# Three banks for the first pair's transposes, a direct copy of the last global rows, and an earlier first comparison of the second routing round

## The chip, the cores and the metric

The kernel runs on one core of one Trainium2 chip. The metric is device time in microseconds for one execution of the whole program; lower is better. The clock given for TensorE (PE) in the profile is the share of full speed that was granted: 1.00 is 2.4 GHz, 0.50 is 1.2 GHz.

## What is computed

Three stages follow each other; each needs all of the one before.

```python
# attention: 4 batches x 8 heads, 512 local + 32 global positions, head dim 64
out_g = softmax(scale * q_g @ [k_g, k_l].T) @ [v_g, v_l]                 # 32 global queries see everything
out_l = softmax([scale * q_l @ k_g.T, where(|i-j| <= 32, scale * q_l @ k_l.T, -1e9)]) @ [v_g, v_l]
x = concat([out_g, out_l]) as (2304 tokens, 512)
# routing: tokens go to 8 experts, 288 each, greedily from the largest logit down
logits = x @ w_gate                                                      # (2304, 8)
for idx in argsort(-logits.flatten()): assign token to expert if both are free
out[tokens of e] = relu(x[tokens of e] @ w1[e]) @ w2[e]
# second network, on all tokens: h = x @ w_in; g = P(h) / (Q(h) + 1e-6); out = g @ w_out
```

## The kernel before, in words

Each engine has a program of its own, and semaphores alone order them. SyncE (SP) issues most loads and stores from one queue, in program order; GpSimd (POOL) issues the large loads of `w_in` and `w_out` and the indexed gathers.

**Attention** walks over 16 pairs of heads. Of each pair TensorE transposes the keys, the queries and a small tile of global keys and queries (`turn` with `kind` 0, 1, 2), all three into the one PSUM bank `pX`; so each kind waits on `s_xe` until the one before it has been copied out. For the first pair ScalarE (ACT) copies the keys to `kT` (`keys`) and the queries to `qT` (`queries`), and VectorE (DVE) copies the globals (`globals_`). The scores need all three. The 32 global rows of a pair end in `og_sb`, from where SP stores them to `x_dram` (`send_global`); the local rows are stored from `o_sb`. VectorE and GpSimd have setup work of their own at the start (`routing_setup_dve`, which waits for GpSimd's `token`).

**The global rows' logits** close the attention. After the last `send_global` SP waits until all global rows lie in `x_dram`, loads them back as `xg` (four loads, one per batch), TensorE transposes `xg` in four blocks into `pX`, ScalarE copies them to `xT_tile`, and TensorE multiplies them with `wg_sb`. `s_lgdone` reaches 2 when VectorE has copied the result to `logit`: then the first routing round starts, and SP and POOL fetch `wout_lo` and `wout_hi`.

**Routing** is done in 8 rounds; each picks one full expert. A round begins on VectorE with `round_begin` and searches a threshold digit by digit: `compare` on VectorE writes `ge`, `count_choices` on TensorE counts with it, `enough` and `any_enough` and `settle` finish the digit. Round 0 runs alone (`first_round_dve`); round e+1 is interleaved with the matmuls of expert e, at the units that `COUNT_AT` names (the first count at unit 2 of the loop body, that is before the third of the four blocks of `hidden(2)`). The beginning of round 1 and its first comparison stand in `experts_dve` ahead of the loop.

**Experts:** the gather brings the 288 rows of the expert (`xrow`, four indexed loads by POOL), TensorE transposes them, ScalarE and VectorE split them in high and low parts (`x_hi`, `x_lo`), the weights likewise (`w1_high`, `w1_low`). `hidden(j)` is 4 blocks of 3 matmuls of 272 columns. VectorE's part before the loop: `w1_low` of two pieces, `split_x` of four, `w1_low` of two, `split_h` of two, then the beginning of round 1.

Of the kernel before, what the change touches and what calls it, by code (L numbers as in the profile page):

```python
# [10 lines left out]
ALU = mybir.AluOpType  # L11
# [28 lines left out]
def routed_ffn(nc, q_l, k_l, v_l, q_g, k_g, v_g, w_gate, w1, w2, w_in, w_out, ra, rb, out):  # L40
# [5 lines left out]
    with ctx:  # L46
# [160 lines left out]
        s_xg = sem("s_xg")  # L207
        s_gxt = sem("s_gxt")
# [69 lines left out]
        def load_qk(sp, n, par):  # L278
            for dst, src in ((kn, k_l), (qn, q_l)):
# [29 lines left out]
        def attention_sp(sp):  # L309
            for n in range(2):  # L310
                load_qk(sp, n, n)
                if n == 0:
                    load_global(sp, 0)
                load_v(sp, n, n)
                if n == 0:
                    gates = w_gate.rearrange("(c p) e -> p c e", p=P)
                    sp.dma_start(wg_sb[:, :, :], gates).then_inc(s_wgate, 16)
                    for h in range(2):
                        rows = slice(h * D, (h + 1) * D)
                        sp.dma_start(wg2[rows, :, h * E:(h + 1) * E], gates[rows, :, :]).then_inc(s_wgate, 16)  # L320

# [6 lines left out]
            def body(n, m, par, last):  # L328
                if last == PAIRS:

                    sp.wait_ge(s_xp, 3 * n + 3)
                    sp.sem_inc(s_sp, 1)
                    load_qk(sp, n + 2, par)

                if not first(n):
                    send_global(n - 1, 1 - par)
                    if last != PAIRS - 1:
                        load_v(sp, n + 1, 1 - par)

                sp.wait_ge(s_o, n + 2)  # L340
                sp.sem_inc(s_sp, 1)
                if last == PAIRS and par == 0:
                    load_global(sp, m + 1)
                sp.dma_start(x_dram[bass.ds(S * (n // HP) + SG, SL), bass.ds(P * (n % HP), P)]
                             .rearrange("(i p) d -> p i d", p=P), o_sb[par][:, :, :]).then_inc(s_xst[par], 16)

            both_parities(sp, body)
            send_global(PAIRS - 1, 1)
            for par in range(2):
                sp.wait_ge(s_ogst[par], 16 * (PAIRS // 2) + 1)  # L350
            for b in range(B):
                sp.dma_start(xg[b * SG:(b + 1) * SG, :], x_dram[b * S:b * S + SG, :]).then_inc(s_xg, 16)

        def attention_pe(pe):
            def turn(par, kind, loaded, use, given):
# [9 lines left out]
                if kind < 2:  # L365
                    src = (kn, qn)[kind][par]
                    for i in range(NI):
                        last = nc.tensor.transpose(pX[:, i * P:(i + 1) * P], src[:, i, :], identf[:, :])  # L368
                else:
                    last = nc.tensor.transpose(pX[:, 0:P], kqgn[:, 2 * par:2 * par + 2, :], identf[:, :])  # L370
# [47 lines left out]
            for kind in range(3):  # L418
                turn(0, kind, 1, kind, 1)
# [64 lines left out]
            for c in range(HP):  # L484
                t = nc.tensor.transpose(pX[:, c * P:(c + 1) * P], xg[:, c * P:(c + 1) * P], identf[:, :])
            t.then_inc(s_gxt, 1)
# [3 lines left out]
            for c in range(HP):  # L490
                t = nc.tensor.matmul(pO[:, 0:E], xT_tile[:, c * P:(c + 1) * P], wg_sb[:, c, :], start=c == 0, stop=c == HP - 1)
# [10 lines left out]
        def attention_act(act):  # L502
# [29 lines left out]
            queries(0, 1)  # L532
# [24 lines left out]
            copy(xT_tile[:, :], pX[:, :]).then_inc(s_gxe, 1)  # L557

        def attention_dve(dve):
            copy = nc.vector.tensor_copy  # L560

            def globals_(par, use):
                dve.wait_ge(s_xp, use + 1)
                copy(kT[par][:, :, P:P + SG], pX[:, 0:SG].unsqueeze(1).to_broadcast([P, NI, SG]))
                nc.vector.tensor_scalar(qgT[par][0:D, 0, :], pX[0:D, SG:2 * SG], SCALE, None, ALU.mult)
                nc.vector.tensor_scalar(qgT[par][D:P, 1, :], pX[D:P, SG:2 * SG], SCALE, None, ALU.mult).then_inc(s_xe, 1)
# [22 lines left out]
            globals_(0, 2)  # L589
# [475 lines left out]
        def wout_lo_back(sp):  # L1065
            sp.wait_ge(s_lgdone, 2)
            sp.wait_ge(s_xst[0], 16 * (PAIRS // 2) + 1)
            sp.wait_ge(s_xst[1], 16 * (PAIRS // 2) + 1)
            sp.wait_ge(s_kept, 16 * NPART)
            sp.dma_start(wout_lo[:, :, :].rearrange("p c f -> p (c f)").bitcast(F32), wout_lo_dram[:, :]).then_inc(s_back, 16)  # L1070

        def split_pool(pool):
# [36 lines left out]
            pool.wait_ge(s_xst[1], 16 * (PAIRS // 2) + 1)  # L1109
            pool.dma_start(wout_hi[:, :, :], rows).then_inc(s_hi, 16)  # L1110
# [392 lines left out]
        def experts_dve(dve):  # L1503
# [10 lines left out]

            for n in range(2):
                w1_low(dve, n, 0)
# [8 lines left out]
            round_begin(dve, 1)  # L1525
            compare(dve, 1, 0)
# [183 lines left out]
        def _(sp):  # L1710
            sp.dma_start(coef[:, 0:4], ra.partition_broadcast(P)).then_inc(s_coef, 16)
            sp.dma_start(coef[:, 4:6], rb.partition_broadcast(P)).then_inc(s_coef, 16)
# [13 lines left out]
        def _(act):  # L1726
            act.preload_act_table_set("natural_log_exp_and_others")
# [32 lines left out]
```

## Time and profile before

| what | value |
|---|---|
| median of 3 runs | 979.16 us |
| lowest and highest run | 978.23 and 983.57 us |
| the profiled execution's own time | 978.41 us |
| its span, first to last instruction | 976.7 us |
| mean granted TensorE clock | 0.959 |

The profiled execution is 0.75 us faster than the median, and 1.7 us of it lie outside the span. Times in the rows count from the start of the span.

### The profile page before, as it was taken

What the parts mean: (1) busy time and instruction counts of PE and PEld (TensorE: products, weight loads), DVE (VectorE), ACT (ScalarE), POOL (GpSimd) and SP (SyncE); (2) the same over time, 40 slices, a digit from 0 to 9 for tenths busy, and PEclk for the clock granted to TensorE, in tenths of its full rate; (3) what the DMA queues carried; (4) which work ended last, traced back from release to release, by engine and by line L of the source; (5) the groups of instructions that cost most, each with busy time, mean ns of one, the idle gap of its engine ahead of it and who ended that gap; (6) DMA issues with size and microseconds to landing.
All of it is one profiled execution on the core that took longest, in us unless ns stands there. A gap on an engine that the chain in (4) does not pass through costs nothing.

```text
span 976.7 us, 22314 instructions
## 1 busy us (share of the span) xinstructions
PE 859.2 (88%) x7748; PEld 795.2 (81%) x7748; DVE 771.0 (79%) x2081; ACT 497.2 (51%) x1092; POOL 145.1 (15%) x150
## 2 busy tenths in 40 slices
PE   5898878973289999999999999999999999999994
PEld 3777666752278989998999899899989988999894
DVE  4666656656488988998898989889988988996683
ACT  3666646640234743672385257337634843772661
POOL 2234342000201011102010210201021010103001
PEclk9999989985599999999999999999999999999997
DMA  5789988429423002303200330231033012203000
GB/s 105 193 260 244 269 240 246 105 53 313 141 87 97 15 29 82 109 0 104 90 23 0 108 109 0 65 111 42 0 109 103 6 34 92 91 0 107 3 1 23
DMA packets 119086, 93.03 MB, mean 95 GB/s; under 512 B 77072, under 2 KB 101648, under 8 KB 117392
## 3 DMA queue, kind: packets, MB, share of 16 engines
q1 hardware_dynamic: 101824, 58.51, 21.2%
q0 software_dynamic: 17232, 34.14, 11.5%
q8 instruction: 17, 0.28, 0.1%
q14 instruction: 13, 0.11, 0.0%
HBM read 79.47 MB, written 13.11 MB: 95 GB/s over the span
## 4 chain that ended last, share of the span: by engine, by line
PE 58%; DVE 20%; issue 8%; DMA 5%; SPq 4%; ACT 3%; POOL 1%; DVEq 1%; ACTq 0%; POOLq 0%
PE pS L1280 11%; PE pS L1282 9%; PE pS L1281 9%; PE pT L1280 3%; PE pT L1281 3%; PE pT L1282 3%; PE pO L1013 2%; DMA vedge<-in_v_g 2%; PE pS L376 2%; DVE g_lo L1550 2%; DMA qn<-in_q_l 2%; SPq L282 2%; DVE ge L879 1%; PE pX L368 1%; PE pO L396 1%
## 5 line engine op out<-in xcount | busy, mean ns | idle before, releaser
L1280 PE MATMUL pS<-x_hi,win_hi 128*128 128x272 f32 x512 | 150.0, 293 | 3.7 <-DVE x_lo L1545 3.0
L1282 PE MATMUL pS<-x_hi,win_lo 128*128 128x272 f32 x512 | 148.2, 290 | 0.0
L1281 PE MATMUL pS<-x_lo,win_hi 128*128 128x272 f32 x512 | 147.6, 288 | 0.0
L1698 POOL DMA_INDIRECT out<-orow,number x32 | 44.8, 1401 | 384.6 <-DVE orow L1662 334.3
L1280 PEld LDWEIGHTS pS<-x_hi,win_hi 128*128 128x128 f32 x512 | 96.4, 188 | 6.1 <-DVE x_lo L1545 4.5
L1281 PEld LDWEIGHTS pS<-x_lo,win_hi 128*128 128x128 f32 x512 | 96.4, 188 | 0.0
L1282 PEld LDWEIGHTS pS<-x_hi,win_lo 128*128 128x128 f32 x512 | 96.3, 188 | 0.0
L1280 PE MATMUL pT<-g_hi,wout_hi 128*128 128x272 f32 x256 | 75.9, 296 | 15.9 <-DVE g_lo L1550 15.9
L1280 PE MATMUL pS<-x_hi,w_hi 128*128 128x272 f32 x256 | 81.5, 318 | 0.6 <-DVE w_lo L1216 0.6
L1280 PE MATMUL pS<-h_hi,w_hi 128*128 128x272 f32 x256 | 78.3, 306 | 0.6 <-DVE w_lo L1536 0.6
L1424 ACT ACTIVATE h_hi<-pS 128x272 fp32r<-128x272 f32 x64 | 25.4, 397 | 104.7 <-PE pS L1282 104.5
L1282 PE MATMUL pS<-x_hi,w_lo 128*128 128x272 f32 x256 | 75.3, 294 | 0.0
L1281 PE MATMUL pS<-x_lo,w_hi 128*128 128x272 f32 x256 | 75.2, 294 | 0.0
L1673 POOL DMA_INDIRECT xrow<-x_rows,number_next x32 | 38.2, 1194 | 243.2 <-DVE number_next L986 206.8
L1281 PE MATMUL pT<-g_lo,wout_hi 128*128 128x272 f32 x256 | 74.3, 290 | 0.0
L1282 PE MATMUL pT<-g_hi,wout_lo 128*128 128x272 f32 x256 | 74.3, 290 | 0.0
L1282 PE MATMUL pS<-h_hi,w_lo 128*128 128x272 f32 x256 | 73.8, 288 | 0.0
L1281 PE MATMUL pS<-h_lo,w_hi 128*128 128x272 f32 x256 | 73.7, 288 | 0.0
L527 ACT ACTIVATE prob<-pS,negmax 128x224 f32<-128x224 f32 x128 | 55.5, 445 | 35.0 <-DVE negmax L578 35.0
L1459 ACT ACTIVATE den<-pS 128x544 f32<-128x544 f32 x64 | 39.5, 618 | 57.5 <-PE pS L1282 57.5
L1470 ACT ACTIVATE g_hi<-num 128x544 fp32r<-128x544 f32 x64 | 42.2, 660 | 44.0 <-DVE num L1573 43.4
L578 DVE CUSTOM_DVE_ANT_0 pS<-pS,mask 128x224 f32<-128x224 f32 x128 | 46.3, 421 | 23.1 <-PE pS L376 23.0
(251 smaller groups left out, 2630.1 us busy)
## 6 DMA issues: line engine op xcount, KB each, us to landing
w_raw<-in_moe_w SPq DMA_DIRECT2D x64, 512.0 KB, 5.2
kn<-in_k_l SPq DMA_DIRECT2D x32, 128.0 KB, 2.7
qn<-in_q_l SPq DMA_DIRECT2D x32, 128.0 KB, 3.1
vn<-in_v_l SPq DMA_DIRECT2D x16, 256.0 KB, 3.0
x_rows<-o_sb SPq DMA_DIRECT2D x16, 256.0 KB, 3.5
stage<-in_moe_w_in POOLq DMA_DIRECT2D x4, 1024.0 KB, 5.4
win_hi<-in_moe_w_in POOLq DMA_DIRECT2D x4, 1024.0 KB, 8.3
stage<-in_moe_w_out POOLq DMA_DIRECT2D x4, 1024.0 KB, 9.4
```

What stands on the lines that cost most here:

```text
L282: sp.dma_start(dst[par][:, :, h * D:(h + 1) * D], row.rearrange("(i p) d -> p i d", p=P))\
L376: last = nc.tensor.matmul(score(i, h), qT[par][rows, i * P:(i + 1) * P], kT[par][rows, i, :], start=True, stop=True)
L527: e = nc.scalar.activation(prob[:, i, h, :], score(i, h), ACT.Exp, scale=-1.0, bias=negmax[par][:, c:c + 1], accum_out=rowsum[par][:, c:c ...
L578: e = nc.vector.tensor_tensor_reduce(out=part, in0=part, in1=mask[:, i, :], scale=-1.0, scalar=-FULL, op0=ALU.add, op1=ALU.min, accum_out= ...
L1280: nc.tensor.matmul(dst, hi, x_hi, start=start, stop=False)
L1281: nc.tensor.matmul(dst, hi, x_lo, start=False, stop=False)
L1282: return nc.tensor.matmul(dst, lo, x_hi, start=False, stop=stop)
L1424: nc.scalar.activation(h_hi[:, j, :], bank("h", j)[:, 0:CAP], ACT.Relu).then_inc(s_hh, 1)
L1459: nc.scalar.activation(den[i][:, :, :], h, ACT.Square)
L1470: nc.scalar.activation(g_hi[k % 2][:, :, :], num[k % 2][:, :, :], ACT.Copy).then_inc(s_gh, 1)
L1673: nc.gpsimd.indirect_dma_start(xrow[:, s, :], None, x_dram, bass.IndirectOffsetOnAxis(number_next[:, s:s + 1].bitcast(U32), 0))\
L1698: nc.gpsimd.indirect_dma_start(out, bass.IndirectOffsetOnAxis(number[:, s:s + 1].bitcast(U32), 0), orow[s][:, :], None).then_inc(s_send, 16)
```

## The change

Loads: SP's first loads are the keys; the queries of the first pair are issued from ScalarE's queue, as ScalarE's first instructions; the two small loads of `coef` go behind the second pair's loads. The first pair's three transposes go to `pX`, `pO` and `pT[1]` without waiting for each other; the queries are copied out by VectorE instead of ScalarE. Global rows: `xg` is loaded from `x_dram` during the last pair, all but the last pair's 32 x 128 block, which two DMAs bring from `og_sb` to `xg` directly, ahead of its store to `x_dram`; the last block is transposed to `pT[0]` and copied out by itself. The waits for the stores move to the loads of `wout_lo` and `wout_hi`. Routing: `round_begin` and `compare` of round 1 stand first in VectorE's part of the experts.

```diff
         def attention_sp(sp):
             for n in range(2):
-                load_qk(sp, n, n)
                 if n == 0:
+                    load_qk(sp, 0, 0, ((kn, k_l),))
                     load_global(sp, 0)
+                else:
+                    load_qk(sp, n, n)
...
+            sp.dma_start(coef[:, 0:4], ra.partition_broadcast(P)).then_inc(s_coef, 16)
+            sp.dma_start(coef[:, 4:6], rb.partition_broadcast(P)).then_inc(s_coef, 16)
...
+                if last == PAIRS - 1:
+                    sp.wait_ge(s_ogst[0], 16 * (PAIRS // 2) + 1)
+                    for b in range(B):
+                        cols = DM if b < B - 1 else DM - P
+                        sp.dma_start(xg[b * SG:(b + 1) * SG, 0:cols], x_dram[b * S:b * S + SG, 0:cols]).then_inc(s_xg, 16)
                 sp.wait_ge(s_o, n + 2)
...
+            sp.wait_ge(s_og, PAIRS + 1)
+            for h in range(2):
+                sp.dma_start(xg[(B - 1) * SG:B * SG, DM - P + h * D:DM - P + (h + 1) * D], og_sb[1][h * SG:(h + 1) * SG, :])\
+                    .then_inc(s_xglast, 16)
             send_global(PAIRS - 1, 1)
-            for par in range(2):
-                sp.wait_ge(s_ogst[par], 16 * (PAIRS // 2) + 1)
-            for b in range(B):
-                sp.dma_start(xg[b * SG:(b + 1) * SG, :], x_dram[b * S:b * S + SG, :]).then_inc(s_xg, 16)
...
             for kind in range(3):
-                turn(0, kind, 1, kind, 1)
+                turn(0, kind, 1, 0, 1, (pX, pO, pT[1])[kind])
...
             for c in range(HP):
-                t = nc.tensor.transpose(pX[:, c * P:(c + 1) * P], xg[:, c * P:(c + 1) * P], identf[:, :])
-            t.then_inc(s_gxt, 1)
+                if c == HP - 1:
+                    pe.wait_ge(s_xglast, 32)
+                home = pX[:, c * P:(c + 1) * P] if c < HP - 1 else pT[0][:, 0:P]
+                t = nc.tensor.transpose(home, xg[:, c * P:(c + 1) * P], identf[:, :])
+                if c >= HP - 2:
+                    t.then_inc(s_gxt, 1)
             pe.wait_ge(s_gxe, 1)
...
             for c in range(HP):
+                if c == HP - 1:
+                    pe.wait_ge(s_gxe, 2)
                 t = nc.tensor.matmul(pO[:, 0:E], xT_tile[:, c * P:(c + 1) * P], wg_sb[:, c, :], start=c == 0, stop=c == HP - 1)
...
             keys(0, 0)
-            queries(0, 1)
...
-            copy(xT_tile[:, :], pX[:, :]).then_inc(s_gxe, 1)
+            copy(xT_tile[:, 0:DM - P], pX[:, 0:DM - P]).then_inc(s_gxe, 1)
+            act.wait_ge(s_gxt, 2)
+            copy(xT_tile[:, DM - P:DM], pT[0][:, 0:P]).then_inc(s_gxe, 1)
...
-            globals_(0, 2)
+            dve.wait_ge(s_xp, 2)
+            nc.vector.tensor_scalar(qT[0][:, :], pO[:, :], SCALE, None, ALU.mult).then_inc(s_xe, 1)
+            globals_(0, 2, pT[1])
...
+            round_begin(dve, 1)
+            compare(dve, 1, 0)
             for n in range(2):
                 w1_low(dve, n, 0)
...
-            round_begin(dve, 1)
-            compare(dve, 1, 0)
             w1_low(dve, 4, 0)
...
         @block.scalar
         def _(act):
+            load_qk(act, 0, 0, ((qn, q_l),))
             act.preload_act_table_set("natural_log_exp_and_others")
```

The start of SP's queue before (numbers behind a name tell two buffers of one kind apart: `kn_58` is the first pair's, `kn_59` the second's):

```order
L1711 DMA coef<-in_moe_a 128x4
L1712 DMA coef<-in_moe_b 128x2
L282 DMA kn_58<-in_k_l 128x4x64 x2
L282 DMA qn_56<-in_q_l 128x4x64 x2
L287 DMA kqgn<-in_k_g 32x4x64
```

and in the changed kernel:

```order
L283 DMA kn_58<-in_k_l 128x4x64 x2
L288 DMA kqgn<-in_k_g 32x4x64
L288 DMA kqgn<-in_q_g 32x4x64
L294 DMA vn_61<-in_v_l 128x8x64
L298 DMA vedge_63<-in_v_l 32x7x64
```

Two loads of `coef` and two of the queries no longer stand ahead of the loads of the globals, the values and the second pair.

SP's queue at the end of the attention, before (`og_sb_86` holds the global rows of pair 14, `og_sb_87` those of pair 15):

```order
L325 DMA x_rows<-og_sb_86 2x32x64
L344 DMA x_rows<-o_sb_85 128x4x128
L325 DMA x_rows<-og_sb_87 2x32x64
L352 DMA xg<-x_rows 32x512 x4
L1070 DMA wout_lo<-wout_low 128x8192
```

and in the changed kernel:

```order
L330 DMA x_rows<-og_sb_86 2x32x64
L349 DMA xg<-x_rows 32x512 x3
L349 DMA xg<-x_rows 32x384
L354 DMA x_rows<-o_sb_85 128x4x128
L360 DMA xg<-og_sb_87 32x64 x2
L330 DMA x_rows<-og_sb_87 2x32x64
L1091 DMA wout_lo<-wout_low 128x8192
```

The four loads of `xg` move ahead of the last pair's local rows, and two small ones from `og_sb` take the place behind which TensorE waits.

VectorE between the first round's list (`number_next`) and the loop over the experts, before:

```order
L986 TENSOR_TENSOR number_next<-whole 68x4
L1216 TENSOR_TENSOR w_lo_111<-w_raw_112,w_hi_110 128x512 x2
L1508 TENSOR_TENSOR x_lo<-pS,x_hi 128x272 x4
L1216 TENSOR_TENSOR w_lo_114<-w_raw_115,w_hi_113 128x512 x2
L1512 SCALAR_TENSOR_TENSOR h_lo<-pS,h_hi 128x272 x2
L845 TENSOR_TENSOR open_logit<-logit,closed 128x136
L847 TENSOR_REDUCE held<-owner 128x17
L849 TENSOR_REDUCE key<-open_logit 128x17
```

and in the changed kernel, from the end of the moved piece:

```order
L891 TENSOR_SCALAR y<-digit 128x17
L898 TENSOR_TENSOR ge<-y,kval 128x10x32
L898 TENSOR_TENSOR ge<-y,kval 128x8x32
L901 TENSOR_TENSOR z<-y,digit 128x17
L1239 TENSOR_TENSOR w_lo_111<-w_raw_112,w_hi_110 128x512 x2
L1531 TENSOR_TENSOR x_lo<-pS,x_hi 128x272 x4
L1239 TENSOR_TENSOR w_lo_114<-w_raw_115,w_hi_113 128x512 x2
L1535 SCALAR_TENSOR_TENSOR h_lo<-pS,h_hi 128x272 x2
L1239 TENSOR_TENSOR w_lo_117<-w_raw_118,w_hi_116 128x512
```

The whole beginning of round 1 with its comparison has moved from behind the last `h_lo` to ahead of the first `w_lo`.

## Rows read from the trace of the kernel before

**Rows 1.** The page: busy time of engines; shares of the chain that ended last.

```profile
PE 859.2 (88%) x7748; PEld 795.2 (81%) x7748; DVE 771.0 (79%) x2081; ACT 497.2 (51%) x1092; POOL 145.1 (15%) x150
...
PE 58%; DVE 20%; issue 8%; DMA 5%; SPq 4%; ACT 3%; POOL 1%; DVEq 1%; ACTq 0%; POOLq 0%
```

**Rows 2.** Timeline, start: start, length, engine, line, operation [idle before it <-what ended it].

```profile
0.82 0.39 SPq L1711 DMA_DIRECT2D coef<-in_moe_a  x1
...
1.74 0.98 SPq L282 DMA_DIRECT2D kn<-in_k_l  x2
...
2.76 1.07 SPq L282 DMA_DIRECT2D qn<-in_q_l  x2
...
7.50 1.08 PE L368 MATMUL pX<-identf,kn 128*128 128x128 f32 x4 [7.50 <-DMA qn<-in_q_l]
...
8.67 0.06 DVE L805 MEMSET whole<- 68x1 f32 x1
...
12.17 0.29 DVE L564 COPY kT<-pX 128x128 f32<-128x128 f32 x1 [3.44 <-PE pX L370]
...
12.81 1.86 PE L376 MATMUL pS<-kT,qT 64*128 64x224 f32 x8 [0.79 <-DVE qgT L566]
...
14.61 1.11 PE L368 MATMUL pX<-identf,kn 128*128 128x128 f32 x4
```

**Rows 3.** The chain in order of time, start: start, length, piece.

```profile
3.31 3.84 DMA qn<-in_q_l
```

**Rows 4.** Timeline, end of the attention.

```profile
207.00 0.53 SPq L325 DMA_DIRECT2D x_rows<-og_sb  x1
...
212.25 0.69 DVE L621 TENSOR_TENSOR o_sb<-pX,rowinv 128x512 f32<-128x512 f32 x1 [0.36 <-PE pX L472]
...
214.12 0.52 SPq L325 DMA_DIRECT2D x_rows<-og_sb  x1
216.17 1.75 SPq L352 DMA_DIRECT2D xg<-x_rows  x4
...
219.52 1.12 PE L485 MATMUL pX<-identf,xg 128*128 128x128 f32 x4 [5.82 <-DMA xg<-x_rows]
...
221.32 1.87 PE L491 MATMUL pO<-wg_sb,xT_tile 128*128 128x8 f32 x8 [0.69 <-ACT xT_tile L504]
223.23 0.17 DVE L642 COPY logit<-pO 128x8 f32<-128x8 f32 x1 [9.01 <-PE pO L491]
```

**Rows 5.** The chain, end of the attention.

```profile
214.12 1.98 DMA x_rows<-og_sb
...
217.49 1.98 DMA xg<-x_rows
```

**Rows 6.** Timeline, from the first round to the experts.

```profile
253.62 1.29 DVE L1216 TENSOR_TENSOR w_lo<-w_raw,w_hi 128x512 fp32r<-128x512 f32 x2 [0.88 <-ACT w_hi L1212]
...
263.42 2.04 PE L1286 MATMUL pS<-identf,xrow 68*128 68x68 f32 x16 [11.38 <-DMA xrow<-x_rows,number_next]
...
264.56 1.80 DVE L1508 TENSOR_TENSOR x_lo<-pS,x_hi 128x272 fp32r<-128x272 f32 x4 [9.65 <-ACT x_hi L1421]
...
271.18 0.29 DVE L845 TENSOR_TENSOR open_logit<-logit,closed 128x136 f32<-128x136 f32 x1
...
274.43 0.66 PE L1013 MATMUL pO<-ge,choice 128*8 128x32 bf16 x17 [3.32 <-DVE ge L879]
```

**Rows 7.** One line, all gathers: duration in ns, lowest/median/highest.

```profile
L1673 POOL DMA_INDIRECT xrow<-x_rows,number_next x32: 1101/1134/1472, 253.9 to 842.0; - x32
```

**Rows 8.** Stretches: busy time of each engine, granted clock, DMA share, GB/s.

```profile
277.00:278.00 1.00, 1.00 (x7) 1.00 (x6) 0.88 (x4) 0.00 (x0) 0.00 (x0) 0.50 0.00 0
```

**Rows 9.** The chain, one matmul of 272 columns at either clock.

```profile
276.57 0.23 PE pS L1281
...
430.10 0.13 PE pS L1280
```

**Rows 10.** The chain, middle of the attention: the longest wait for a load.

```profile
108.70 8.43 DMA vedge<-in_v_g
```

More of the change, by code:

```diff
@@ L207, in routed_ffn @@
         s_xg = sem("s_xg")
+        s_xglast = sem("s_xglast")
         s_gxt = sem("s_gxt")
@@ L276, in routed_ffn, with load_qk @@
         QKD, VD = 4, 5
-        def load_qk(sp, n, par):
-            for dst, src in ((kn, k_l), (qn, q_l)):
+        def load_qk(sp, n, par, which=((kn, k_l), (qn, q_l))):
+            for dst, src in which:
                 for h in range(2):
@@ L367, in turn @@
                     for i in range(NI):
-                        last = nc.tensor.transpose(pX[:, i * P:(i + 1) * P], src[:, i, :], identf[:, :])
+                        last = nc.tensor.transpose(home[:, i * P:(i + 1) * P], src[:, i, :], identf[:, :])
                 else:
-                    last = nc.tensor.transpose(pX[:, 0:P], kqgn[:, 2 * par:2 * par + 2, :], identf[:, :])
+                    last = nc.tensor.transpose(home[:, 0:P], kqgn[:, 2 * par:2 * par + 2, :], identf[:, :])
                 last.then_inc(s_xp, 1)
@@ L556, in attention_act, with globals_ @@
             act.wait_ge(s_gxt, 1)
-            copy(xT_tile[:, :], pX[:, :]).then_inc(s_gxe, 1)
+            copy(xT_tile[:, 0:DM - P], pX[:, 0:DM - P]).then_inc(s_gxe, 1)
+            act.wait_ge(s_gxt, 2)
+            copy(xT_tile[:, DM - P:DM], pT[0][:, 0:P]).then_inc(s_gxe, 1)
         def attention_dve(dve):
             copy = nc.vector.tensor_copy
-            def globals_(par, use):
+            def globals_(par, use, home=pX):
                 dve.wait_ge(s_xp, use + 1)
-                copy(kT[par][:, :, P:P + SG], pX[:, 0:SG].unsqueeze(1).to_broadcast([P, NI, SG]))
-                nc.vector.tensor_scalar(qgT[par][0:D, 0, :], pX[0:D, SG:2 * SG], SCALE, None, ALU.mult)
-                nc.vector.tensor_scalar(qgT[par][D:P, 1, :], pX[D:P, SG:2 * SG], SCALE, None, ALU.mult).then_inc(s_xe, 1)
+                copy(kT[par][:, :, P:P + SG], home[:, 0:SG].unsqueeze(1).to_broadcast([P, NI, SG]))
+                nc.vector.tensor_scalar(qgT[par][0:D, 0, :], home[0:D, SG:2 * SG], SCALE, None, ALU.mult)
+                nc.vector.tensor_scalar(qgT[par][D:P, 1, :], home[D:P, SG:2 * SG], SCALE, None, ALU.mult).then_inc(s_xe, 1)
             def probs(n, i):
@@ L1068, in wout_lo_back @@
             sp.wait_ge(s_xst[1], 16 * (PAIRS // 2) + 1)
+            for par in range(2):
+                sp.wait_ge(s_ogst[par], 16 * (PAIRS // 2) + 1)
             sp.wait_ge(s_kept, 16 * NPART)
@@ L1109, in split_pool @@
             pool.wait_ge(s_xst[1], 16 * (PAIRS // 2) + 1)
+            for par in range(2):
+                pool.wait_ge(s_ogst[par], 16 * (PAIRS // 2) + 1)
             pool.dma_start(wout_hi[:, :, :], rows).then_inc(s_hi, 16)
@@ L1710, in _ @@
         def _(sp):
-            sp.dma_start(coef[:, 0:4], ra.partition_broadcast(P)).then_inc(s_coef, 16)
-            sp.dma_start(coef[:, 4:6], rb.partition_broadcast(P)).then_inc(s_coef, 16)
             attention_sp(sp)
```

2 lines of the change are left out of this document (1 added, 1 removed).

## The prediction

> **What bounds the kernel now.** The page comes first [rows 1]: TensorE is busy 88% of the span and holds 58% of the chain that ended last. That is the average; the change touches only three short places where TensorE stands still, so each is read from the timeline and the chain of its own stretch. At the start, TensorE's first instruction waits 7.50 us for the queries' load, and the scores begin at 12.81 [rows 2]. At the end of the attention it waits 5.82 us for `xg`, and the logits are complete at 223.23 + 0.17 [rows 4]. On entering the experts it waits 3.32 us for `ge` [rows 6]. Each place is one thread of dependent steps with nothing beside it, so time won there is won for the whole kernel, unless something later gives it back.
>
> **The start.** What is removed: 0.92 us of `coef` issues ahead of the keys (0.82 to 1.74), 1.07 us of query issues on SP [rows 2], and the turns at one bank. Before, the last query load is issued at 3.31 and lands 3.84 later, at 7.15 [rows 3]; from there to the scores it takes 12.81 - 7.15 = 5.66 us: keys transposed, copied, queries transposed, copied, globals transposed, copied.
>
> Now both queues issue from 0.82. If the second query load starts half of 1.07 later, at 1.36, and again needs 3.84, it lands at 5.20; if only the `coef` time is won, at 7.15 - 0.92 = 6.23. TensorE starts 0.35 behind (7.50 against 7.15) and transposes four and four blocks without a pause, 1.08 each [rows 2]: queries are ready between 7.7 and 8.75. VectorE must copy them, and its own setup ends at 8.67 + 0.06 = 8.73 [rows 2]. So VectorE, not the load, decides over nearly the whole range: it begins at 8.75. Its copy of 128x512 from PSUM is not in the trace; the nearest row is another VectorE operation of 128x512 that reads PSUM, 0.69, and I take 0.67. The globals then need 12.81 - 12.17 = 0.64 to the scores [rows 2]. The scores begin at 8.75 + 0.67 + 0.64 = 10.06, **2.75 earlier**. ScalarE's copy of the keys runs beside VectorE's work; it waits for nothing else.
>
> What is late next: the second pair's loads. Before, its keys are transposed at 14.61, directly behind the scores (12.81 + 1.86 = 14.67), without waiting [rows 2]. SP reaches these loads 0.92 + 1.07 = 1.99 earlier, the scores end 2.75 earlier, so the loads may be late by anything from 0 to 0.76. I take 0.3, nearer to the end that shows no wait. `coef` is read only after the attention, so its new place costs nothing; if it did reach the chain, it would be the 0.92 again.
>
> Start: 2.75 - 0.3 = **2.45**. Lower bound: no load lands earlier at all (7.15 + 0.35 + 2 x 1.08 + 0.05 + 0.67 + 0.64 = 11.02), 1.8, less 0.76 = 1.0. Upper bound 2.8.
>
> **The global rows.** Before: `og_sb` is ready; its store is issued at 214.12 and takes 1.98; four loads are issued from 216.17, the last at 217.49, landing 1.98 later [rows 5], at 219.47; four transposes (1.12), a copy, eight matmuls (1.87), and the copy to `logit` begins at 223.23 [rows 4]. Now two DMAs are issued at 214.12; the second starts about 0.53 later, the length of the store's issue [rows 4], at 214.65. A DMA from one on-chip tile to another does not occur before; on either side stand the store of the same rows and the load of 64 KB, both 1.98 [rows 5], and I take that: 216.63. Then one transpose, a quarter of 1.12 (0.3), and the eight matmuls: the first six need blocks copied long before, and behind their 1.4 us ScalarE copies the last block. With 0.1 for two hand-overs, 216.63 + 0.3 + 1.87 + 0.1 = 218.90: **4.3 earlier**. Bounds: 3.84 for the DMA as in [rows 3] leaves 2.4; a matmul block at TensorE's full clock in place of the half one after the wait would add at most half of 1.87, so 5.2.
>
> The cover: the four early loads are issued after the store of pair 14, at 207.00 + 0.53 + about 2 for its landing = 209.5; with 1.75 of issue [rows 4] and 1.98 they land by 213.3, before TensorE needs them. On SP, pair 15's store of local rows is behind them, and it was issued only after `o_sb` at 212.25 + 0.69 [rows 4], later than the last load is issued (211.3). Without this cover of 1.7 the local rows, not the chain, would be late: they are read by the gather 40 us on. The store of pair 15's globals now goes last on SP, about one microsecond later than before, again for the gather. The loads of `wout_lo` and `wout_hi` wait for that store too; it lands near 217.3, before the logits at 218.9. They keep their distance to the routing, so all of the first round moves as one piece.
>
> **The second round's comparison.** Before, VectorE idles 0.88 us ahead of the first `w_lo` (253.62, done at 254.91) and 9.65 us ahead of `x_lo` at 264.56 [rows 6]. The moved piece begins at 271.18 and lets TensorE's count start at 274.43 [rows 6]: 3.25 us, with the second half of the comparison some 3.7. It now begins at 252.74 in the old count of time, ends near 256.4, and `w_lo` follows until 257.7; TensorE needs that only behind its transposes, which start at 263.42 [rows 6]. So the move is hidden by an idle stretch with some 6 us to spare. TensorE's wait of **3.32** goes.
>
> A second gain lies in the clock. After that wait the granted clock falls to 0.50 although TensorE works again; the stretch 277 to 278 runs at it [rows 8]. A matmul of 272 columns then takes 0.23 instead of 0.13 [rows 9]. The 12 matmuls of `hidden(3)` ran that way: 12 x 0.10 = **1.2**. Without the wait I expect no fall. Against the sum of 4.5, VectorE's later steps of the same round (copy of `h_lo`, `w_lo`, next comparison) are closer behind TensorE; I take off 0.1: **4.4**. Bounds: 3.3 if the clock falls all the same, 4.6.
>
> **Sum.** 2.45 + 4.3 + 4.4 = 11.15. From the profiled execution's 978.41 that is 967.3; it lies 0.75 under the median, so the same step from the median gives 968.0. I forecast **967.6**.
>
> **Rivals.**
> *The gather is held up.* VectorE's moved piece now runs while POOL makes the descriptors of the first gather (first start 253.9 [rows 7]). If POOL had to stand until 252.74 + 3.25 = 256.0, the gather and everything behind it would be 2.1 late: 967.6 + 2.1 = 969.7. Against it: the 32 gathers take 1101 to 1472 ns with a median of 1134 [rows 7], while VectorE is busy 79% of the span [rows 1]; the longest is the one with only a `w_lo` beside it. For it: none of the small copies and shifts with one operand is known to have run beside a gather. The Trainium skill (SBUF — State Buffer, the box on the "DVE blocks DMA" trap under "SBUF: two separate sides") says that some VectorE copies lock POOL out of a port that it needs to write descriptors; by that rule such a loss is possible here, and the narrow spread of the gathers does not show one. Chance 0.06.
>
> *The attention swallows the start's gain.* The middle of the attention waits for loads, up to 8.43 us at a time [rows 10]. If its end were set by the transfers and not by its beginning, 2.45 would be lost: 970.0. Against: the big loads of POOL and the pairs' loads all start from semaphores of the pairs (`s_og`, `s_xp`), so they move with the start. Chance 0.15.
>
> *No measurable change.* Inside 0.5% (974.3 to 984.1, about what a measurement of this kernel can tell) at most 4.9 of the 11.15 may be left. That needs the start lost and also the direct copy of the last rows or the comparison worth half of what I take, or one more wait of 8.43 in the attention (976.0). Chance 0.08.
>
> *Slower.* One mechanism: new collisions of loads in the attention, where SP's loads of a pair queue behind POOL's large ones. At 8.43 each [rows 10] it takes two more than now to pass 11.15 + 4.9 = 16.1: 967.6 + 16.9 = 984.5. For: such waits are there, and their length varies. Against: nothing in the middle is issued at another distance than before. Chance 0.03.
>
> **Numbers.** My forecast, all three gains arriving, 0.62, with a range of its own from 965.5 to 970; the start lost 0.15; the gather held up 0.06; a luckier middle of the attention, some 3 us less waiting (964.5), 0.06; no change 0.08; slower 0.03. A range from 964 to 972 leaves out only the last two and part of the lucky case. Faster by over 0.5%: 0.62 + 0.15 + 0.06 + 0.06 = 0.89.
>
> **What the profile after would show.** Start: the queries' transposes behind the keys' without idle time, VectorE's copy of `pO` at about 8.75 directly behind its setup, scores near 10.1. If VectorE waits there for TensorE, the load was the limit. End of the attention: 4.8 us from the issue of the DMAs out of `og_sb` to the copy to `logit` (218.90 - 214.12) in place of 9.1. Experts: no idle time of TensorE ahead of the first count, and no half clock in `hidden(3)`. The prediction is wrong if the DMA between tiles takes much over 2 us, if the attention from the first scores to the last `og_sb` is longer than before, or if TensorE waits for `w_lo` or the gather where it did not.

## The result, and the profile after

The changed kernel takes 965.23 us (median; 962.68 to 970.73), the kernel before, run beside it, 979.7 (978.23 to 983.57). The ratio of the times is 0.9865, with a 95% interval of 0.9833 to 0.9897: 13.2 us less, between 10.1 and 16.4. The whole interval lies beyond the 0.5% that the prediction takes as the limit of what can be told, and the time lies inside the predicted range. The profiled execution after took 962.68 us, the fastest of its four runs; its span is 960.7, 16.0 less than before.

The page of the changed kernel, as in [rows 1]: TensorE has 6.6 us less of busy time, and the chain looks the same. So the page alone does not say where 16 us went; the three places do.

```profile
PE 852.6 (89%) x7748; PEld 789.9 (82%) x7748; DVE 770.8 (80%) x2082; ACT 496.8 (52%) x1092; POOL 144.6 (15%) x150
...
PE 57%; DVE 20%; issue 8%; DMA 6%; ACT 3%; SPq 3%; POOL 1%; DVEq 1%; ACTq 0%; POOLq 0%
```

The timeline of the start, changed kernel (against [rows 2]):

```profile
0.82 1.09 ACTq L283 DMA_DIRECT2D qn<-in_q_l  x2
...
0.82 0.99 SPq L283 DMA_DIRECT2D kn<-in_k_l  x2
...
5.64 1.08 PE L378 MATMUL pX<-identf,kn 128*128 128x128 f32 x4 [5.64 <-DMA qn<-in_q_l]
...
6.52 1.06 PE L378 MATMUL pO<-identf,qn 128*128 128x128 f32 x4
...
8.68 0.06 DVE L824 MEMSET whole<- 68x1 f32 x1
...
8.78 0.69 DVE L607 TENSOR_SCALAR qT<-pO 128x512 f32<-128x512 f32 x1
...
10.02 1.86 PE L386 MATMUL pS<-kT,qT 64*128 64x224 f32 x8 [2.23 <-DVE qgT L583]
...
11.94 1.09 PE L378 MATMUL pX<-identf,kn 128*128 128x128 f32 x4
...
15.18 1.24 PE L386 MATMUL pS<-kT,qT 64*128 64x224 f32 x8
```

The queries are transposed directly behind the keys. VectorE's copy begins without idle time behind its own setup, so VectorE and not the load sets the scores' begin, at 10.02 instead of 12.81. The second pair's keys follow at 11.94, only 0.06 after the scores' end.

The timeline of the end of the attention, changed kernel (against [rows 4]):

```profile
209.43 0.28 DVE L603 TENSOR_SCALAR og_sb<-pT,rowinv_g 64x64 f32<-64x64 f32 x1
...
209.74 1.27 SPq L360 DMA_DIRECT2D xg<-og_sb  x2
...
212.22 0.33 PE L498 MATMUL pT<-identf,xg 128*128 128x128 f32 x1 [2.36 <-DMA xg<-og_sb]
212.39 0.97 PE L507 MATMUL pO<-wg_sb,xT_tile 128*128 128x8 f32 x8
...
213.39 0.17 DVE L661 COPY logit<-pO 128x8 f32<-128x8 f32 x1 [3.48 <-PE pO L507]
```

From the issue of the DMAs to the copy to `logit` it is 213.39 - 209.74 = 3.65 us, in place of 9.11. The eight matmuls take 0.97 in place of 1.87.

The timeline on entering the experts, changed kernel (against [rows 6]):

```profile
244.07 1.21 POOL L1696 DMA_INDIRECT xrow<-x_rows,number_next  x1 [29.06 <-issue]
...
245.59 1.14 POOL L1696 DMA_INDIRECT xrow<-x_rows,number_next  x1 [0.30 <-issue]
...
246.78 1.29 DVE L1239 TENSOR_TENSOR w_lo<-w_raw,w_hi 128x512 fp32r<-128x512 f32 x2
247.03 1.43 POOL L1696 DMA_INDIRECT xrow<-x_rows,number_next  x1 [0.30 <-issue]
248.76 1.10 POOL L1696 DMA_INDIRECT xrow<-x_rows,number_next  x1 [0.30 <-issue]
253.50 2.05 PE L1309 MATMUL pS<-identf,xrow 68*128 68x68 f32 x16 [11.31 <-DMA xrow<-x_rows,number_next]
...
254.65 1.80 DVE L1531 TENSOR_TENSOR x_lo<-pS,x_hi 128x272 fp32r<-128x272 f32 x4 [6.58 <-ACT x_hi L1444]
...
260.46 0.58 PE L1032 MATMUL pO<-ge,choice 128*8 128x32 bf16 x17
```

The count has no wait in front of it, and VectorE still idles 6.58 ahead of `x_lo`: the moved piece fits into the idle stretch. The first gather takes 1.21.

Cut at six events, the traces of before, of the changed kernel, and of the main experiments below give this (us; "middle" runs from the first to the last `og_sb` of the attention, "gather" from `number_next` to the transposes of `xrow`):

| kernel | to first `og_sb` | middle | to `logit` | first round | gather | to first count | to sixth count |
|---|---|---|---|---|---|---|---|
| before | 31.36 | 182.39 | 9.48 | 29.35 | 10.84 | 11.01 | 19.74 |
| changed | 29.25 | 180.18 | 3.96 | 29.35 | 10.76 | 6.96 | 18.40 |
| start_only | 29.32 | 179.54 | 9.39 | 29.35 | 10.44 | 11.43 | 20.55 |
| rows_only | 31.58 | 181.14 | 5.15 | 29.36 | 10.30 | 10.85 | 19.82 |
| compare_only | 31.43 | 183.67 | 9.51 | 29.37 | 10.67 | 7.26 | 18.40 |
| setup_first | 29.36 | 183.22 | 4.80 | 29.35 | 10.52 | 7.35 | 18.39 |

Before against changed: 2.1 at the start, 2.2 in the middle, 5.5 at the logits, 0.1 at the gather, 4.05 and 1.3 at the counts, 15.3 in all; the remaining 0.7 of the 16.0 lie behind the sixth count, spread over 682 us. Of the change only the early loads of `xg` fall into the middle, near its end. It comes out between 179.5 and 183.7 in these six kernels, shortest in start_only, which lacks these loads, and long in setup_first, which has all of the change; so its 2.2 are not credited to the change.

### The profile page after: what moved, and what is told of

Same layout as the page of the kernel before. It is cut to its first block, busy times and chain, and to the rows that moved or that the text cites. A ratio compares the mean times of both kernels' runs of the same rounds, so it can differ in the third digit from the quotient of the medians.

```text
span 960.7 us, 22317 instructions
## 1 busy us (share of the span) xinstructions
PE 852.6 (89%) x7748; PEld 789.9 (82%) x7748; DVE 770.8 (80%) x2082; ACT 496.8 (52%) x1092; POOL 144.6 (15%) x150
## 4 chain that ended last, share of the span: by engine, by line
PE 57%; DVE 20%; issue 8%; DMA 6%; ACT 3%; SPq 3%; POOL 1%; DVEq 1%; ACTq 0%; POOLq 0%
PE pS L1303 11%; PE pS L1305 9%; PE pS L1304 9%; PE pT L1303 3%; PE pT L1304 3%; PE pT L1305 3%; DMA vedge<-in_v_g 2%; PE pO L1032 2%; DVE g_lo L1573 2%; PE pS L386 2%; DMA qn<-in_q_l 2%; DVE ge L898 1%; DVE num L1594 1%; PE pX L1305 1%; PE pO L1304 1%
## 6 DMA issues: line engine op xcount, KB each, us to landing
h_hi<-in_moe_w_out POOLq DMA_DIRECT2D x4, 1024.0 KB, 11.4
```

## The experiments

Three kernels do one part alone, and a fourth goes on from the changed kernel. Their times, against runs of before on the same chip (978.41 median):

| kernel | median | ratio, 95% interval | us by the ratio |
|---|---|---|---|
| start_only | 977.59 | 0.9986 [0.9963, 1.0008] | -1.4 |
| rows_only | 973.44 | 0.9941 [0.9918, 0.9965] | -5.8 |
| compare_only | 974.26 | 0.9957 [0.9941, 0.9974] | -4.2 |
| setup_first | 967.32 | 0.9871 [0.9841, 0.9902] | -12.6 |

**start_only.** The loads, the three banks and VectorE's copy as in the change; global rows and comparison as before.

```diff
+            load_qk(act, 0, 0, ((qn, q_l),))                      # ScalarE's queue
...
-                turn(0, kind, 1, kind, 1)
+                turn(0, kind, 1, 0, 1, (pX, pO, pT[1])[kind])
...
```

> Only the start is changed (loads, three banks, VectorE's copy); the global rows and the comparison are as before. Theory (the three gains add, and the middle of the attention only varies from run to run): scores begin at 10.0 in place of 12.8, the first og_sb some 2.1 earlier, total 2 us faster (977.5 where the kernel before takes 979.7). Rival (starting sooner also takes collisions of loads out of the attention): the stretch from the first scores to the last og_sb is shorter by 2 or more in this kernel too, total 4 to 5 us faster. Other rival (the attention swallows the start): same time as before.

The scores begin at 10.02, as in the full change, but the first `og_sb` comes 2.04 sooner and not 2.8, and the time falls by 1.4 with an interval from 3.6 less to 0.8 more. The part works in the trace; the time alone does not tell it from nothing. In this trace the middle is 2.9 shorter than before, as the first rival would have it, but the 4 to 5 us that it gave the whole are outside the interval.

**rows_only.** The early loads of `xg` and the direct copy alone.

```diff
...
+            for h in range(2):
+                sp.dma_start(xg[(B - 1) * SG:B * SG, ...], og_sb[1][h * SG:(h + 1) * SG, :]).then_inc(s_xglast, 16)
             send_global(PAIRS - 1, 1)
...
```

> Only the early loads of xg and the direct copy of the last global rows. Theory: 4.0 us from the last og_sb to the copy to logit in place of 9.5, the last eight matmuls at full clock (about 1.0 in place of 1.87), total 5.5 us faster (974.2). Rival (the clock after the wait is chance, the wait being over 2 us long): matmuls at half clock, 4.9 from og_sb to logit, total 4.3 faster.

It saves 5.8 us, the largest of the three. The timeline of rows_only at the same place:

```profile
215.85 0.48 PE L494 MATMUL pT<-identf,xg 128*128 128x128 f32 x1 [2.70 <-DMA xg<-og_sb]
...
216.12 1.72 PE L503 MATMUL pO<-wg_sb,xT_tile 128*128 128x8 f32 x8
```

and its stretches (busy time of PE, PEld, DVE, ACT and POOL, then the granted clock, DMA share, GB/s):

```profile
214.00:215.00 1.00, 0.00 (x0) 0.00 (x0) 0.00 (x0) 0.00 (x0) 0.00 (x0) 1.00 0.11 21
215.00:216.00 1.00, 0.15 (x1) 0.15 (x2) 0.00 (x0) 0.00 (x0) 0.00 (x0) 0.69 0.09 20
216.00:217.00 1.00, 1.00 (x6) 1.00 (x7) 0.00 (x0) 0.46 (x3) 0.00 (x0) 0.50 0.02 5
```

Here the wait is 2.70 and not 2.36, the granted clock falls to 0.50 (1.2 GHz) within it, and the same matmuls take 1.72: `og_sb` to `logit` is 5.15 in place of 3.96.

**compare_only.** `round_begin` and `compare` of round 1 moved, nothing else.

```diff
+            round_begin(dve, 1)
+            compare(dve, 1, 0)
             for n in range(2):
                 w1_low(dve, n, 0)
...
-            round_begin(dve, 1)
-            compare(dve, 1, 0)
```

> Only the beginning of round 1 and its first comparison are moved. Theory: no wait of TensorE ahead of the first count (3.3 before), hidden(3) at full clock (1.2 won), total 4.4 us faster (975.3), and up to 0.7 more if the clock rises sooner after the gather as it did in the changed kernel. Rival (the gather is held up by VectorE's piece): from number_next to the transposes of xrow 12.9 instead of 10.8, total 2.3 faster.

It saves 4.2 us by time; in the trace 3.75 up to the first count and 1.34 up to the sixth. The gather stage is 10.67, not longer than before's 10.84. The three parts add up to -11.4, the whole change to -13.2 [-16.4, -10.1]: they do not help or hinder each other measurably.

**setup_first.** The changed kernel, with VectorE's constants ahead of its steps that wait for GpSimd's `token`, so that its setup ends sooner.

```diff
         def routing_setup_dve(dve):
-            dve.wait_ge(s_const, 8)
             step = [0]
...
             link(nc.vector.memset(whole[:, NSUB:NSUB + 1], 0.0))
+            dve.wait_ge(s_const, 8)
...
```

> The changed kernel, with VectorE's constant memsets of the routing setup ahead of the three operations that wait for GpSimd's token. Theory (VectorE's setup, not the load, set the start): setup ends near 6.7 in place of 8.7, the copy of the queries starts when their transposes end, near 7.7, scores near 9.0 instead of 10.0, and 0.5 to 1 us off the total (964.5). Rival (the load or the second pair's loads set it): scores earlier, but TensorE then waits for the second pair's keys, and the first og_sb is no earlier than 29.25.

The scores begin at 8.90, 1.1 sooner still, and the first `og_sb` at 29.36, no sooner. Timeline of setup_first:

```profile
8.90 1.86 PE L386 MATMUL pS<-kT,qT 64*128 64x224 f32 x8 [1.17 <-DVE qgT L583]
12.29 1.09 PE L378 MATMUL pX<-identf,kn 128*128 128x128 f32 x4 [1.53 <-issue]
```

TensorE now waits 1.53 us ahead of the second pair's keys. The view does not say for what; the trace does. The transposes of a pair's keys wait on one semaphore for all four of its loads, keys and queries, and the last of the four lands at 12.20, when the keys have long been there (10.61) and so have the gate weights (8.99), for which TensorE also waits at this place. So it is the limit that the prediction named as next, and it stands just behind the one that was removed: in the changed kernel the four have landed at 11.85, where the scores end at 11.88.

**start_loads and start_banks** take the start apart: the loads alone, and the banks with VectorE's copy alone.

```diff
+            load_qk(act, 0, 0, ((qn, q_l),))                      # start_loads
...
+                turn(0, kind, 1, 0, 1, (pX, pO, pT[1])[kind])     # start_banks
```

> From the start's change only the loads (queries from ScalarE's queue, coef late); one bank and ScalarE's copy of the queries as before; global rows and comparison as before. Theory: the last query load lands near 5.3 in place of 7.15 and the old chain of 5.66 follows, so scores near 10.95, 1.9 before the 12.8 of the kernel before. Rival (issuing from two queues wins nothing but the coef time): landing at 6.2, scores at 11.9.

> From the start's change only the three banks and VectorE's copy of the queries; the loads in the old order on SP's queue. Theory: load lands at 7.15, transposes without a pause, queries ready near 9.7, scores near 11.0, 1.8 sooner than before. Together with the loads alone that is 3.7, more than the 2.79 that both have in one kernel, because VectorE's setup until 8.7 then stands in the way. Rival (the copies between the transposes cost nothing): scores at 12.4 or later.

The scores begin at 11.08 and 11.02, about 1.75 sooner with each half; both together give 2.79. With the banks alone the load is late (TensorE begins at 7.69, VectorE waits 1.05 for it); with the loads alone the turns at one bank remain. The first `og_sb` comes at 31.32 and 31.53, against 31.36 before: nothing is left of 1.75. In start_banks most of it goes in a wait for the second pair's loads, which still stand where they stood before; timeline of start_banks:

```profile
14.35 1.09 PE L368 MATMUL pX<-identf,kn 128*128 128x128 f32 x4 [1.47 <-issue]
```

In start_loads TensorE does not wait there; what went is a matter of its pace (see below). One run each, 977.58 and 981.23, beside 978.39 for before.

**begin_only.** The changed kernel with `round_begin` at the new place but `compare` back at the old one.

```diff
             round_begin(dve, 1)
-            compare(dve, 1, 0)
...
                 split_h(j)
+            compare(dve, 1, 0)
```

> The changed kernel, with only round_begin of round 1 early and its comparison back behind the last h_lo. The count then waits only for half a comparison: theory that the clock falls after a wait of 3.3 but not after one below 1: wait of 0.5 to 0.9 ahead of the first count, hidden(3) at full clock, first count to second count 3.3 as in the changed kernel. Rival (the clock falls after any pause there): hidden(3) at half clock, 4.5 from first to second count.

The timeline of begin_only:

```profile
266.05 0.67 PE L1032 MATMUL pO<-ge,choice 128*8 128x32 bf16 x17 [0.61 <-DVE ge L898]
266.65 0.40 PE L1303 MATMUL pS<-x_hi,w_hi 128*128 128x272 f32 x1
```

and the stretch behind it:

```profile
267.00:268.00 1.00, 1.00 (x9) 0.82 (x8) 1.00 (x5) 0.29 (x1) 0.00 (x0) 1.00 1.02 381
```

The wait is 0.61 in place of 3.32, and the clock stays at 1.00 over the matmuls behind it; before, it was 0.50 there [rows 8]. So the slow matmuls of `hidden(3)` belong to the long wait and are a gain of their own. The other traces agree: in all five with the long wait the clock falls to 0.50 during it or within 2 us behind it, in none of the eight without it. One run: 968.99.

**wlo_late.** The changed kernel with `w_lo` held back until the gathers have landed.

```diff
             compare(dve, 1, 0)
+            dve.wait_ge(s_xrow, 16 * NSUB)
             for n in range(2):
                 w1_low(dve, n, 0)
```

> The changed kernel, with the first two w_lo pieces made to wait until the gathered rows have landed, so that no large two-operand subtraction runs beside the gather's descriptors. Theory (the w_lo lengthens the one gather that runs beside it, 1.43 against 1.10 to 1.21): all four gathers 1.10 to 1.21, number_next to the transposes of xrow 0.3 shorter than 10.76. Rival (the durations are chance): one of them stays at 1.4, and the stretch is as long.

The third gather, beside `w_lo` in the changed kernel, falls from 1.43 to 1.11, and the gather stage from 10.76 to 10.20 (253.44 - 243.24). The stage proves little: in begin_only, where nothing is held back, it takes 10.17. Timeline of wlo_late:

```profile
244.56 1.22 POOL L1697 DMA_INDIRECT xrow<-x_rows,number_next  x1 [29.04 <-issue]
246.08 1.14 POOL L1697 DMA_INDIRECT xrow<-x_rows,number_next  x1 [0.30 <-issue]
247.53 1.11 POOL L1697 DMA_INDIRECT xrow<-x_rows,number_next  x1 [0.31 <-issue]
248.94 1.10 POOL L1697 DMA_INDIRECT xrow<-x_rows,number_next  x1 [0.30 <-issue]
```

The first gather still has the beginning of round 1 beside it and takes 1.22, as in the changed kernel; in start_only, without these steps beside it, it takes 1.21, so they show no price. A `w_lo` subtraction beside a gather can lengthen it, and before it did so too (the first gather, 1.47), but not each time: of the eleven traces that have one there, seven have that gather at 1.42 to 1.68 and four at 1.14 to 1.31. Timeline of begin_only, both subtractions beside the second gather:

```profile
250.72 1.14 POOL L1696 DMA_INDIRECT xrow<-x_rows,number_next  x1 [0.30 <-issue]
250.96 1.29 DVE L1239 TENSOR_TENSOR w_lo<-w_raw,w_hi 128x512 fp32r<-128x512 f32 x2
```

What decides it is open. One run: 963.27.

**rows_by_dram.** The changed kernel with the last block sent through `x_dram`; the other loads stay early.

```diff
-                sp.dma_start(xg[..., DM - P + h * D:...], og_sb[1][h * SG:(h + 1) * SG, :])
+                sp.dma_start(xg[..., DM - P + h * D:...], x_dram[(B - 1) * S:(B - 1) * S + SG, ...])   # behind send_global
```

> The changed kernel, but the last global rows go to DRAM first and the one block is loaded from there; the four other loads stay early. It divides the gain of the global rows into the early loads and the direct copy. Theory (the hop through DRAM costs a store of about 2.0 with its wait, and the longer wait lets TensorE's clock fall): from the last og_sb to the copy to logit about 3.96 + 2.0 + 0.1 of issue + 0.9 of half clock = 7.0 us, the wait for xg about 4.5 in place of 2.36, the single transpose and eight matmuls at half clock (1.72 to 1.87). Rival (the direct copy is what matters little, since the two loads overlap with the matmuls of the early blocks): 5 us or less, because the matmuls of six blocks could run first; that would need TensorE to begin them before the last transpose. Time by the theory 965 to 971, not told from the changed kernel by one run.

From `og_sb` to `logit` it takes 6.41. The chain of rows_by_dram at this place:

```profile
211.48 1.98 DMA x_rows<-og_sb
213.84 1.61 DMA xg<-x_rows
```

TensorE waits 3.96 for `xg`, and the eight matmuls run at half clock (1.71), as before. So the early loads are worth 9.48 - 6.41 = 3.1, and the direct copy 1.3 to 1.6 more at the same clock (to 5.15 in rows_only, 4.80 in setup_first), 2.5 where the clock stayed full (3.96). The theory's 7.0 was 0.6 too much, in part because the load landed in 1.61, sooner than the larger loads of `xg` (1.75 to 2.0). One run: 967.06.

**pair1_sooner.** setup_first with the second pair's keys and queries loaded ahead of the first pair's values; TensorE's wait for the gate weights moves from the first scores to the first logits.

```diff
                     load_qk(sp, 0, 0, ((kn, k_l),))
                     load_global(sp, 0)
-                else:
-                    load_qk(sp, n, n)
+                    load_qk(sp, 1, 1)
                 load_v(sp, n, n)
...
```

> The changed kernel with VectorE's setup behind its first copies (as in setup_first), and the second pair's queries and keys loaded ahead of the first pair's values; the wait for the gate weights moves from the first scores to the first logits. Theory (after setup_first, the second pair's loads are what stands in the way): scores begin near 8.9, the second pair's keys are transposed directly behind them at about 10.8 without the wait of 1.53, and the first og_sb comes 1 to 1.5 us sooner than 29.36, near 28.2. Rival (TensorE's clock takes it): the scores and transposes of the two pairs still run at half pace to about 15 us whatever is waited for, and the first og_sb comes within 0.5 us of 29.3. Second rival: the values of the first pair, now later by two issues of about 1.1, are late for the first pair's output, and og_sb comes later than 29.4. In time at most 1 us against 967.3, inside what the middle of the attention varies by (179.5 to 183.7).

The wait for the second pair's keys is gone: scores at 9.34 (the first load landed 0.4 later in this execution), the second pair's keys at 11.14, directly behind. And the first `og_sb` comes at 29.26, again no sooner: in this execution the rival was right. Time 966.58, ratio 0.9867 [0.9843, 0.989]. Timeline of pair1_sooner, the second pair's scores:

```profile
14.50 1.87 PE L385 MATMUL pS<-kT,qT 64*128 64x224 f32 x8
```

They take 1.87, where in the changed kernel they begin later, at 15.18, and take 1.24. What the earlier begin won, the slower pace took back. That is not fixed by the program: best, below, has the same start, and its first `og_sb` comes at 28.43.

**best.** pair1_sooner, with wlo_late, and the two DMAs out of `og_sb` on two queues.

```diff
-            for h in range(2):
-                sp.dma_start(xg[...], og_sb[1][h * SG:(h + 1) * SG, :])
+            sp.dma_start(xg[...], og_sb[1][0:SG, :])
+            act.dma_start(xg[...], og_sb[1][SG:2 * SG, :])
```

> All that the experiments point to, on top of the changed kernel: pair1_sooner, the two DMAs out of the last og_sb issued from two queues (SP and ScalarE) instead of one after the other, and the w_lo subtraction behind the gathers. Theory: the wait for xg falls from 2.36 (2.5 to 2.7 in other runs) to about 1.9, the clock stays full over the last logit matmuls each time, og_sb to logit 3.5 us instead of 3.96 to 4.8; the gathers take 1.1 each and number_next to the transposes 10.2 instead of 10.76; with 1 us at the start, 2 us in all: 963 against 965.2. Rival (the DMA out of ScalarE's queue is held behind its copies, or lands no earlier): og_sb to logit stays 3.9 or more, and the time within 1 us of the changed kernel.

The timeline of best:

```profile
214.74 0.64 SPq L358 DMA_DIRECT2D xg<-og_sb  x1
214.75 0.60 ACTq L570 DMA_DIRECT2D xg<-og_sb  x1
...
217.43 0.47 PE L496 MATMUL pT<-identf,xg 128*128 128x128 f32 x1 [2.71 <-DMA xg<-og_sb]
```

and its chain there:

```profile
214.75 2.64 DMA xg<-og_sb
```

The rival was right: issued at the same moment, the two are complete 2.65 after the first issue. In the changed kernel it was 210.43 + 1.75 - 209.74 = 2.44. Both count on one semaphore, so the trace does not tell which of the two came last; 30 of its 32 updates had come after 2.04, the last two after 2.43 and 2.65. The clock has fallen by then, and from `og_sb` to `logit` it takes 5.01. The gather stage takes 10.25, the first `og_sb` comes at 28.43; the middle then takes 186.0. Time 968.94, ratio 0.9877 [0.9858, 0.9896]. None of the kernels that go further is measurably better than the changed kernel.

## Why the prediction was right

**Start: predicted 2.45, found 2.1 at the first `og_sb`.** The steps held closely: VectorE free at 8.74 (8.73), its copy 0.69 (0.67), scores at 10.02 (10.06). That VectorE and not the load decides is shown twice, by the missing wait and by setup_first. The 0.3 for the second pair's loads was 0.06 in this execution and 0.41 in rows_by_dram, whose start is the same. What took 0.7 of 2.79 was not in the sum at all: TensorE's pace. Its first transposes and scores run at about half pace until some moment that differs between executions, even of the same code. At that moment the records of the granted clock in the trace begin, with 1.00:

| kernel | scores begin | wait ahead of the second pair's keys | records of the clock begin | first `og_sb` |
|---|---|---|---|---|
| before | 12.81 | none | 16.84 | 31.36 |
| changed | 10.02 | 0.06 | 15.65 | 29.25 |
| begin_only (start as changed) | 10.01 | 0.13 | 14.21 | 28.59 |
| start_loads | 11.08 | none | 20.64 | 31.32 |
| start_banks | 11.02 | 1.47 | 20.23 | 31.53 |
| setup_first | 8.90 | 1.53 | 16.84 | 29.36 |
| pair1_sooner | 9.34 | none | 18.24 | 29.26 |
| best (start as pair1_sooner) | 8.92 | none | 15.66 | 28.43 |

Before, the slow pace lasts 4.0 us beyond the begin of the scores, in the changed kernel 5.6; 1.6 us more at about half pace cost about the missing 0.7. In start_loads it lasts 9.6 and eats the whole 1.73; in start_banks the wait for the second pair's loads takes 1.47 of the 1.79, and in setup_first more than the 1.1 won. Why the pace rises when it does, and so whether an earlier begin makes it rise earlier, is open with one execution of most kernels. This part's size in time stays open: the interval of start_only, 3.6 less to 0.8 more, holds both 2.45 and nothing.

**The attention swallows the start's gain: not shown.** In the eight kernels whose first `og_sb` comes at 28.4 to 29.4 the middle took 179.5 to 186.0 (mean 182.5), in the five where it comes at 31.3 to 31.6 it took 181.1 to 185.6 (mean 183.3). It does not grow when the start is earlier. Its length goes by two things that fall differently each time: TensorE's idle time, 20.9 to 25.1 us in the thirteen traces (of it 7.9 in start_only and 14.1 in best are waits for loads), and its time at half clock, 6.8 to 13.7. About 0.99 of the one plus 0.47 of the other, fitted to the thirteen, gives each length within 1 us. The two longest transfers of the chain in the changed kernel, and the longest in best:

```profile
104.31 9.09 DMA vedge<-in_v_g
...
127.76 9.69 DMA qn<-in_q_l
```

```profile
143.78 11.73 DMA qn<-in_q_l
```

Such a piece of the chain is the time from the issue of a load to its landing, and not what TensorE waited: of the 8.43 that [rows 10] calls a wait, TensorE stood still for 1.49. Timeline of before:

```profile
117.25 0.44 PE L396 MATMUL pO<-probT,vn 128*64 128x128 f32 x4 [1.49 <-DMA vedge<-in_v_g]
```

TensorE's longest wait for a load there is 4.7, in the changed kernel 4.6, in best 5.0. The price per collision that the rivals used, 8.43, was thus too high; and what was missing is that the middle as a whole swings by several microseconds from one execution to the next, as much as one part of this change is worth.

**Global rows: predicted 4.3, found 4.3 to 5.5.** The DMA out of `og_sb` needed 1.75 to 2.3 to land, with 1.98 assumed. The term was mis-sized in one place: the matmuls "at half clock" after the wait. They were so in rows_only and setup_first, and there `og_sb` to `logit` is 5.15 and 4.80, 4.3 and 4.7 less than before. In the profiled execution after, begin_only and wlo_late they ran at full clock and the stage takes 3.95 to 3.96. The prediction had this as its upper bound (at most half of 1.87); which of the two it is, is chance here. Granted clock of the changed kernel:

```profile
212.00:213.00 1.00, 0.78 (x8) 0.78 (x8) 0.00 (x0) 0.41 (x3) 0.00 (x0) 1.00 0.07 16
213.00:214.00 1.00, 0.35 (x4) 0.26 (x3) 0.52 (x3) 0.05 (x1) 0.14 (x1) 0.81 0.00 0
214.00:215.00 1.00, 0.00 (x0) 0.00 (x0) 0.96 (x4) 0.00 (x0) 1.00 (x1) 0.50 1.66 426
```

It falls only at the end of the matmuls, almost 4 us after TensorE stopped (the last transposes ended at 209.87). In rows_only it had fallen before the wait ended.

**Comparison: predicted 4.4, found 4.05 + 1.3 = 5.4 in the trace, 4.2 [2.5, 5.8] in time.** The wait of 3.32 went, and with it the half clock in `hidden(3)`; begin_only shows the second follows from the first. Not foreseen: the clock also rose sooner. Before, it is 0.50 up to 269 and rises in the stretch from 269 to 270, some 6 us after the transposes of `xrow` began; in the changed kernel it is at 1.00 from 258, 4.5 us after. Those 1.5 us less at half clock are worth 0.7 of the 4.05. This too is chance: over the thirteen traces the rise comes 3.9 to 6.9 us after the transposes began, and start_loads, with the old order, has it after 5.0. What is left is the change's own, 3.35 + 1.34 = 4.7 against 4.4. The 1.3 is at the low end: the five kernels with the old order take 19.7 to 20.6 up to the sixth count, the eight with the new one 18.4 to 18.5.

**The gather held up: refuted.** It would have cost 2.1; the gather stage took 10.76 against 10.84, and in the changed kernel the 32 gathers have a median of 1.152 us (1.134 before, [rows 7]), and the two that have the moved piece beside them take 1.21 and 1.14. The Trainium skill (SBUF — State Buffer, the box on the "DVE blocks DMA" trap under "SBUF: two separate sides") lets some VectorE operations lock GpSimd out while it writes descriptors. No run here shows whether that lock is what lengthens a gather beside `w_lo`, in seven traces of eleven; the small steps of the comparison show no price at all.

**Sum.** 11.15 predicted, 13.2 [10.1, 16.4] found: the forecast lies inside the interval, so that the 2 us between them are not shown to be real. In the profiled execution, with its 16.0, some is luck: the full clock over the eight matmuls (0.9, 1.87 against 0.97), which three of seven kernels with the direct copy had, the sooner rise on entering the experts (0.7), and a middle 2.2 shorter. Without these 12.2 are left.

## What to carry to other kernels

Cost a removed wait together with the clock behind it: here a wait of 3.3 us made the next microseconds of matmuls half as fast, and removing it paid 3.3 and at least 1.3 more. At the start of a program, an earlier begin is worth less than its microseconds if the engine is still at its slow pace or if the next load stands right behind the one that was brought forward: look for that load, and for what else its semaphore counts, before counting the gain. And where the middle of a kernel swings by several microseconds by itself, read each part of a change from its own stage, and ask of each stage's number what the clock did in it; the total tells parts of 1 to 2 us from nothing only with many runs.

## What the runs showed of the hardware that was not expected

- The wait for the direct copy was 2.35 to 2.71 us in seven kernels. Where it was 2.36 or less the eight matmuls behind it took 0.96 to 0.97, where it was 2.50 or more 1.71 or 1.72. But in pair1_sooner the clock was down 1.1 us after TensorE stopped, in setup_first, rows_only and best 2.0 to 2.3 after, in the changed kernel almost 4 us after, when TensorE had worked again: the length of the wait alone does not tell when it falls.
- At the start the stretches say a granted clock of 1.00 while a transpose takes 0.42 instead of the 0.27 of later. The trace has no record of the clock there; the records begin between 14.21 and 20.64, and the views print 1.00 ahead of them. For the slow pace at the start the rows of the clock are no evidence.
- A DMA of 8 KB from one on-chip tile to another landed in 1.75 to 2.3 us from one queue, about as the store of the same rows to DRAM (1.98) and no sooner than the load of one such block from it (1.61). The Trainium skill (DMA: Bandwidth & Descriptors, "Latency and other measured facts") makes the round trip to the target memory the main part of a DMA's fixed cost, with HBM as the slowest target; no run here shows the on-chip target to be faster. The gain of the direct copy is one DMA fewer, not a faster one.
- Two DMAs issued at the same moment from two queues were complete no sooner (2.65 us, one execution) than two from one queue (2.43 to 2.79 in six).
